# Norms of the rounds: fp32r matmuls, and inverse roots on four token columns

## What was changed

The norm of rounds (k > 1) is summed by two fp32r matmuls, of a high part that ScalarE copies out and a low part that GpSimd subtracts, in place of one fp32 matmul. One row of the sums is copied, turned into 128x4 by DMA, its inverse root is guessed by VectorE and improved by GpSimd there, and it goes to DRAM and back to all 128 partitions. The second tile of a round has buffers of its own; its squares come at (1, 13) to (1, 16) and its sum at (1, 22), where they were at (2, 4) to (2, 10) and (2, 14). The diff, with context cut:

```diff
--- before.py
+++ after.py
@@ -277,9 +277,12 @@
...
 MADE_AT = [19 + i * 16 // NPROD for i in range(NPROD)]
 SUMS_BEFORE = (2, 5, 9)
-SQUARE_STEP = (((0, 22), (0, 24), (0, 27)), ((2, 4), (2, 5), (2, 10)))
-NORM_STEP = ((1, 5), (2, 14))
-NORM_X = ((2, 0), (3, 6))
+SQUARE_STEP = (((0, 22), (0, 24), (0, 27)), ((1, 13), (1, 14), (1, 16)))
+SPLIT_SQUARES = ((0, 28), (1, 18))
+NORM_STEP = ((1, 5), (1, 22))
+NORM_X = ((2, 0), (3, 8))
+GUESS = ((1, 15), (2, 9))
+TURN = (6 + 2, 2 * 6)
@@ -526,18 +529,28 @@
...
         norm_room1 = over("norm_room1", [P, 2, TOK], F32, "chunk_in", (FREED - 2) * TOK)
...
+        AFTER_ROOM = (2 * FREED + 3) * TOK
+        second_sum = over("second_sum", [P, TOK], F32, "chunk_in", AFTER_ROOM)
+        second_square = over("second_square", [P, TOK], F32, "chunk_in", AFTER_ROOM + TOK + P)
         def norm_of(k):
...
             if k == 1:
-                return norm_room1[:, 0, :], norm_room1[:, 1, :], None
-            return norm_room[:, 0, :], norm_room[:, 1, :], half_mean[:, :]
+                return norm_room1[:, 0, :], norm_room1[:, 1, :]
+            if k % 2:
+                return second_sum[:, :], second_square[:, :]
+            return norm_room[:, 0, :], norm_room[:, 1, :]
...
             return half_mean[:, k * 12:k * 12 + 12].rearrange("p (x j) -> p x j", x=3)
...
-        ones = over("ones", [P, P], F32, "pow_nat")
+        ones = over("ones", [P, P], F32R, "chunk_in", AFTER_ROOM + TOK)
+        squares_hi = (over("squares_hi0", [P, TOK], F32R, "chunk_in", (2 * FREED + 1) * TOK),
+                      over("squares_hi1", [P, TOK], F32R, "chunk_in", AFTER_ROOM + TOK + P))
+        squares_lo = (over("squares_lo0", [P, TOK], F32R, "chunk_in", 2 * FREED * TOK),
+                      over("squares_lo1", [P, TOK], F32R, "chunk_in", AFTER_ROOM))
@@ -685,7 +698,8 @@
...
         powers_done = sem("powers_done")
         sq_added = [sem("sq_added0"), sem("sq_added1")]
-        norm_step = sem("norm_step")
+        squares_hi_done = sem("squares_hi_done")
+        squares_lo_done = sem("squares_lo_done")
         down2_lo_dve = sem("down2_lo_dve")
@@ -711,6 +725,9 @@
...
         inverse_stored = sem("inverse_stored")
         inverse_in = [sem("inverse_in0"), sem("inverse_in1")]
+        turned_later = sem("turned_later")
+        guess_step = sem("guess_step")
+        inverse_later = [sem("inverse_later0"), sem("inverse_later1")]
         k_weighed = sem("k_weighed")
@@ -843,6 +860,17 @@
...
                 sp.wait_ge(inverse_stored, 16 * (k + 1))
                 sp.dma_start(norm_of(k)[0], inverse_dram[k].unsqueeze(0).broadcast_to([P, TOK])).then_inc(inverse_in[k], 16)
+            def turn_later(k):
+                sp.wait_ge(row_copied, k + 1)
+                sp.dma_start(turned(k)[:, 0, :], norm_of(k)[1][0:1, :].rearrange("o (p j) -> o p j", j=TOK // P))\
+                  .then_inc(turned_later, 16)
+            def spread_later(k):
+                sp.wait_ge(newton, 12 * (k - 1))
+                sp.dma_start(inverse_dram[k].rearrange("(p j) -> p j", j=TOK // P), turned(k)[:, 1, :]).then_inc(inverse_stored, 16)
+                sp.wait_ge(inverse_stored, 16 * (k + 1))
+                sp.dma_start(norm_of(k)[0], inverse_dram[k].unsqueeze(0).broadcast_to([P, TOK])).then_inc(inverse_later[k % 2], 16)
@@ -933,10 +961,16 @@
...
                         load_x2(2 * r + 2)
                         load_x2(2 * r + 3)
+                    for n in range(2):
+                        if g % GROUPS == TURN[n] and r + 1 < ROUNDS:
+                            turn_later(2 * r + 2 + n)
                     if r and g % GROUPS == 8:
...
                     elif g == 8:
                         store(LAST)
+                    for n in range(2):
+                        if g % GROUPS == TURN[n] and r + 1 < ROUNDS:
+                            spread_later(2 * r + 2 + n)
                     if g + RING < ROUNDS * GROUPS:
@@ -1211,8 +1245,14 @@
...
                 elif k > 1:
...
-                    pe.wait_ge(part_added, adds(k // 2 - 1, k % 2, STEPS - 1))
-                nc.tensor.matmul(place, ones[:, :], norm_of(k)[0], start=True, stop=True).then_inc(norm_summed, 1)
+                    pe.wait_ge(part_added, adds(k // 2 - 1, 0, STEPS - 1))
+                if k < 2:
+                    nc.tensor.matmul(place, ones[:, :].bitcast(F32), norm_of(k)[0], start=True, stop=True).then_inc(norm_summed, 1)
+                    return
+                pe.wait_ge(squares_lo_done, k - 1)
+                nc.tensor.matmul(place, ones[:, :], squares_hi[k % 2][:, :], start=True, stop=False, skip_group_check=True)
+                nc.tensor.matmul(place, ones[:, :], squares_lo[k % 2][:, :], start=False, stop=True, skip_group_check=True)\
+                  .then_inc(norm_summed, 1)
@@ -1240,9 +1280,9 @@
...
                         if q > 1:
                             pe.wait_ge(part_added, adds(r, q - 2, STEPS - 1))
-                            if r + 1 < ROUNDS and q - 2 < 2:
-                                pe.wait_ge(norm_step, (2 * r + q - 2) * 3 + 1)
+                            if r + 1 < ROUNDS and q == 2:
+                                pe.wait_ge(row_copied, 2 * r + 4)
                         elif r == 0:
@@ -1361,7 +1401,10 @@
...
                                 down_part(LAST, FT - LATE + i // KT, i % KT)
                         if r + 1 < ROUNDS and (q, s) in NORM_STEP:
-                            norm(2 * r + 2 + q - 1, bank[BANKS[r][q][4]])
+                            n = NORM_STEP.index((q, s))
+                            if n:
+                                pe.wait_ge(row_copied, 2 * r + 3)
+                            norm(2 * r + 2 + n, bank[BANKS[r][1][4]])
                 for n, q, m in BETWEEN:
@@ -1466,18 +1509,24 @@
...
             def copy_row(k):
                 act.wait_ge(norm_summed, k + 1)
-                nc.scalar.activation(norm_of(k)[1][0:1, :], bank[6 + k][0:1, :], ACT.Copy).then_inc(row_copied, 1)
+                place = bank[6 + k] if k < 2 else bank[BANKS[k // 2 - 1][1][4]]
+                nc.scalar.activation(norm_of(k)[1][0:1, :], place[0:1, :], ACT.Copy).then_inc(row_copied, 1)
...
                     act.wait_ge(x2_loaded[k % 2], 16 * (k // 2 + 1))
                     if k > 1:
-                        act.wait_ge(x_normed, k * KT)
+                        act.wait_ge(x_normed, k // 2 * 2 * KT)
                     else:
...
                     act.wait_ge(sq_added[k % 2], k // 2 * 2 + 1)
                 nc.scalar.activation(norm_of(k)[1 if kt else 0], x2_in[k % 2][:, kt, :], ACT.Square).then_inc(squared[k % 2], 1)
+            def split_squares(k):
+                act.wait_ge(sq_added[k % 2], k // 2 * 2 + 2)
+                nc.scalar.activation(squares_hi[k % 2][:, :], norm_of(k)[0], ACT.Copy).then_inc(squares_hi_done, 1)
@@ -1626,6 +1675,9 @@
...
                         if s < COPIES:
                             copy_part(r, q, s)
+                        for n in range(2):
+                            if r + 1 < ROUNDS and NORM_STEP[n] == (q, s - 1):
+                                copy_row(2 * r + 2 + n)
                         for out in SILU_AT:
@@ -1639,6 +1691,8 @@
...
                                 if r + 1 < ROUNDS and SQUARE_STEP[n][kt] == (q, s):
                                     square(2 * r + 2 + n, kt)
+                            if r + 1 < ROUNDS and (q, s) == SPLIT_SQUARES[n]:
+                                split_squares(2 * r + 2 + n)
                         for m in range(KT):
@@ -1862,18 +1916,16 @@
...
                 last.then_inc(inverse_done, 1)
...
-            def norm(k):
-                def chain(ins, n):
-                    ins.then_inc(norm_step, 1)
-                    dve.wait_ge(norm_step, 3 * (k - 2) + n)
-                a, b, half = norm_of(k)
-                dve.wait_ge(norm_summed, k + 1)
-                chain(nc.vector.tensor_scalar(half, bank[BANKS[k // 2 - 1][1 + k % 2][4]], 0.5 / DM, 0.5e-6, ALU.mult, ALU.add), 1)
-                chain(nc.vector.tensor_scalar(a.bitcast(I32), half.bitcast(I32), 1, None, ALU.logical_shift_right), 2)
-                chain(nc.vector.tensor_scalar(a.bitcast(I32), a.bitcast(I32), -1.0, float(0x5F3759DF - 0x400000), ALU.mult, ALU.add), 3)
+            def guess(k):
+                half, y = turned(k)[:, 0, :], turned(k)[:, 1, :]
+                dve.wait_ge(turned_later, 16 * (k - 1))
+                nc.vector.tensor_scalar(half, half, 0.5 / DM, 0.5e-6, ALU.mult, ALU.add).then_inc(guess_step, 1)
+                dve.wait_ge(guess_step, 3 * (k - 2) + 1)
+                nc.vector.tensor_scalar(y.bitcast(I32), half.bitcast(I32), 1, None, ALU.logical_shift_right).then_inc(guess_step, 1)
+                dve.wait_ge(guess_step, 3 * (k - 2) + 2)
+                nc.vector.tensor_scalar(y.bitcast(I32), y.bitcast(I32), -1.0, float(0x5F3759DF - 0x400000), ALU.mult, ALU.add)\
+                  .then_inc(guess_step, 1)
@@ -1881,7 +1933,7 @@
...
```

(59 more changed lines are left out.)

## What the kernel has to compute

```python
def _moe_ref(x, w_gate, w_val, w_out):
    g = x @ w_gate                       # 384 -> 1536
    silu = g * (1.0 / (1.0 + np.exp(-g)))
    val = x @ w_val
    return (silu * val @ w_out).astype(np.float32)

def _moe2_ref(x, w_gate, w_val, w_out, rms_g):
    rms = np.sqrt(np.mean(x * x, axis=-1, keepdims=True) + 1e-06)
    xn = x / rms * rms_g
    ...                                  # then as _moe_ref

def reference(**kwargs):
    attn_out = _attn_ref(**attn_kwargs)
    x = np.ascontiguousarray(attn_out.transpose(0, 2, 1, 3)).reshape(B * S, H * D)
    x = _moe_ref(x=x, **moe_kwargs)
    return _moe2_ref(x=x, **moe2_kwargs)
```

## Baseline

| | us |
|---|---|
| median of 3 runs | 969.92 (968.3 to 974.41) |
| profiled execution | 971.32, span 969.4 |
| TensorE matmuls busy | 952.1 (98%) |
| VectorE, GpSimd, ScalarE busy | 666.4, 550.8, 404.9 |
| TensorE idle before the second norm's matmul, waiting for GpSimd's sum of squares | 0.20 (round 0), 0.23 (round 1) |
| TensorE busy from 640 to 700, 700 to 760, 760 to 820 | 59.40, 59.77, 59.32 of 60.00 |

### Profiler output for the unedited kernel

The page is one execution under the profiler, slowest core; times in us unless marked ns, Lnnn a source line. Parts: engine busy times, 40 slices in busy tenths (PEclk is TensorE's granted clock), DMA queues, the critical chain, the costliest instruction groups (busy, mean ns, idle before and its releaser), DMA issues.

```text
span 969.4 us, 23925 instructions
## 1 busy us (share of the span) xinstructions
PE 952.1 (98%) x9432; PEld 790.0 (81%) x9432; DVE 666.4 (69%) x1074; ACT 404.9 (42%) x853; POOL 550.8 (57%) x441
## 2 busy tenths in 40 slices
PE   7989999999999999999999999999999999999998
PEld 4989998888888888888888888778888778888887
DVE  5886767586767756675415977788677799567670
ACT  5544343334433433443442545445533346344423
POOL 7897876666666565466142406688516788211134
PEclk9999999999999999999999999999999999999999
DMA  7744343444434343533243446343155341344201
GB/s 237 269 148 156 119 157 128 154 146 175 159 120 153 135 153 109 186 134 120 79 158 74 161 154 213 127 163 109 57 204 181 124 163 55 106 178 162 82 1 66
DMA packets 51359, 135.12 MB, mean 139 GB/s; under 512 B 7408, under 2 KB 10928, under 8 KB 51248
## 3 DMA queue, kind: packets, MB, share of 16 engines
q1 hardware_dynamic: 51248, 133.58, 40.1%
HBM read 107.30 MB, written 25.17 MB: 137 GB/s over the span
## 4 chain that ended last, share of the span: by engine, by line
PE 85%; POOL 7%; issue 4%; DVE 2%; DMA 1%; ACT 1%; SPq 0%; DVEq 0%; POOLq 0%; ACTq 0%
PE ps_down L955 8%; PE ps_down L956 7%; PE ps_down L957 7%; PE ps_val L955 6%; PE ps_val L956 6%; PE ps_val L957 6%; PE ps_gate L955 6%; PE ps_gate L957 6%; PE ps_gate L956 6%; PE ps_level L1064 4%; PE ps_level L1269 3%; PE ps_level L1270 3%; PE ps_level L1271 3%; PE ps_val L1269 1%; PE ps_val L1270 1%
## 5 line engine op out<-in xcount | busy, mean ns | idle before, releaser
L2075 POOL TENSOR_TENSOR h_lo<-h_raw,h_hi 128x512 fp32r<-128x512 f32 (+1 forms) x84 | 111.9, 1333 | 203.9 <-ACT h_hi L1387 195.1
L955 PE MATMUL ps_down<-h_hi,down_hi 128*128 128x512 f32 (+1 forms) x360 | 135.5, 376 | 0.8 <-POOL h_lo L2075 0.8
L956 PE MATMUL ps_down<-h_hi,down_lo 128*128 128x512 f32 (+1 forms) x360 | 132.6, 368 | 0.0
L957 PE MATMUL ps_down<-h_lo,down_hi 128*128 128x512 f32 (+1 forms) x360 | 132.5, 368 | 0.0
L1674 DVE TENSOR_TENSOR h_raw<-h_raw,ps_val 128x512 f32<-128x512 f32 (+1 forms) x84 | 51.1, 608 | 88.8 <-PE ps_val L957 86.4
L1387 ACT ACTIVATE h_hi<-h_raw 128x512 fp32r<-128x512 f32 (+1 forms) x84 | 48.0, 571 | 137.8 <-DVE h_raw L1674 137.7
L955 PE MATMUL ps_gate<-x_hi,up_weights 128*128 128x512 f32 (+1 forms) x252 | 94.2, 374 | 0.0
L955 PE MATMUL ps_val<-x_hi,up_weights 128*128 128x512 f32 (+1 forms) x249 | 90.4, 363 | 1.7 <-ACT y_last L1433 1.7
L957 PE MATMUL ps_gate<-x_lo,up_weights 128*128 128x512 f32 (+1 forms) x252 | 91.2, 362 | 0.0
L956 PE MATMUL ps_gate<-x_hi,up_weights 128*128 128x512 f32 (+1 forms) x252 | 91.2, 362 | 0.0
L956 PE MATMUL ps_val<-x_hi,up_weights 128*128 128x512 f32 (+1 forms) x249 | 89.9, 361 | 0.0
(11 more groups left out here) (298 smaller groups left out, 2372.1 us busy)
## 6 DMA issues: line engine op xcount, KB each, us to landing
ring<-sums_dram SPq DMA_DIRECT2D x72, 640.0 KB, 4.9
r_block<-in_r_blk_dram SPq DMA_DIRECT2D x22, 768.0 KB, 4.8
chunk_in<-in_a_t_dram SPq DMA_DIRECT2D x24, 512.0 KB, 3.6
chunk_in<-in_a_n_dram SPq DMA_DIRECT2D x22, 384.0 KB, 4.5
sums_dram<-sum_lo SPq DMA_DIRECT2D x24, 320.0 KB, 3.0
staging<-in_weights_dram SPq DMA_DIRECT2D x18, 384.0 KB, 4.1
raw<-in_blocks_dram SPq DMA_DIRECT2D x8, 576.0 KB, 5.8
sums_dram<-sum_hi SPq DMA_DIRECT2D x12, 320.0 KB, 2.5
```

The source lines that it names most:

```text
L955: nc.tensor.matmul(dst, w_hi, x_h, start=first, stop=False)
L956: nc.tensor.matmul(dst, w_lo, x_h, start=False, stop=False)
L957: return nc.tensor.matmul(dst, w_hi, x_l, start=False, stop=last)
L2075: nc.gpsimd.tensor_tensor(h_lo[:, f % 3, 0:WIDTH[t]], h_raw[:, f % 2, 0:WIDTH[t]], h_hi[:, f % 3, 0:WIDTH[t]].bitcast(F32), ALU.subtract). ...
```

## Timing with the edit

Change in run time: +0.9%.

| | us |
|---|---|
| changed kernel, median of 6 runs | 978.83 (977.68 to 981.06) |
| kernel before, beside it | 971.25 (968.3 to 974.41) |
| ratio | 1.009, 95% interval 1.007 to 1.0111 |
| profiled execution | 979.29, span 977.5 (before: 971.32, span 969.4) |

The change makes the kernel slower, by 7.6 us between the medians (6.8 to 10.8 by the interval of the ratio). In the page of the changed kernel, parts 1 and 2, GpSimd (POOL) has lost 44 us of its 550.8; TensorE has the same number of matmul records, but in one slice in which the granted clock (PEclk) was 9 it now is 8, and its busy share falls from 98% to 97%.

The account below looks back on a forecast made before the run. TensorE, busy for 98% of the span, was taken as the bound. 969.9 - 2.1 saved + 8 of standing gave about 976 us, with a little taken off for a possibly shorter chain: 975.5, range 969 to 979.5.

Parts of the forecast that it names:

- the work taken from GpSimd: In the norms, twelve 128x512 passes each become four-column passes; worth nothing by itself, since GpSimd and VectorE have slack.
- The length of the chain: Before each round's second norm: GpSimd free at about 603.1 us, then 5.4 us of passes, low part ready at 608.5.
- One stand: Ahead of each round's second norm, TensorE, done with step (1, 22) at 604.66, waits about 4 us.
- The step that failed: At the second norms, TensorE's standing in two rounds was priced at 8 us in all and not caught up.
- The saving: On TensorE, four norms at 0.46 us for 0.87 save 1.7; two 0.2 us waits before second norms go: 2.1 together.
- A change within 1%: For the whole kernel's time: chance 0.85, against 0.01 for faster and 0.14 for slower by over 1%.
- The way to the other side: On GpSimd, passes little over 0.1 us and a prompt guess shrink the standstill below the saving: 968.5 us; no separate chance.

## Looking back

### Why the prediction was right in its direction, and where it fell short

**Main cause.** The changed kernel is slower, 978.83 us against 971.25, because GpSimd runs the first tile's twelve small Newton passes ahead of the additions of the second tile's squares, and TensorE, which sets the pace, stands for it twice in each of two rounds: 2.15 + 2.18 and 2.14 + 2.17, 8.7 us in all. Behind each pair its clock is halved for a while, 5.2 us more. With GpSimd's two pieces of work in the other order and nothing else changed the kernel took 967.51 us, 11.3 less, and was faster than the kernel before (ratio 0.9968, interval 0.995 to 0.9986).

**What bounds the kernel.** In the forecast it was said that TensorE sets the pace and that the work taken from GpSimd is worth nothing by itself. That held nearly: GpSimd lost 44 us, the kernel won none of it directly. But lighter GpSimd work did help VectorE, see below.

**The length of the chain.** The forecast had GpSimd free at 603.1 us and the low part ready at 608.5 on the clock of the trace before, with TensorE standing about 4 us a round, 8 in all. Measured, in round 0 and put back by the 1.5 us that this execution was ahead: 603.7 and 609.0, with 4.33 of standing a round, 8.7 in all. The twelve passes were put at 0.2 to 0.25 us each; they took 0.20 but started 0.28 apart, which is the 0.6 us. The three passes behind them took 602.26 to 607.55, 5.3 us for a forecast 5.4. The forecast also called the second norm's place eight steps earlier; from (2, 14) to (1, 22) it is twenty-two. Its sum did not use that number.

**Where TensorE stands.** One stand was forecast, ahead of the second norm. There are two of equal length. The first is a step earlier, since ScalarE works through its list in order: its third square waited 7.20 us for GpSimd's first addition, and the SiLU that frees a PSUM bank for step (1, 22) stood behind it. With the second norm moved four steps later, only this stand remained (2.14 us) and the kernel took 971.39 us. The sum of the standing was hardly harmed by this, as both waits hang on the same chain; but that there are two stands bears on the next step.

**The step that failed: the clock.** The forecast priced a stand at its length, 8 us, and had no term for what follows it. Behind the stands the granted clock is 0.50 for over 5 us in each round, the 1.2 GHz level in place of 2.4, and 512-column matmuls start 0.43 us apart: in round 0 that is 5.61 us for thirteen, where 2.95 is usual, so 2.7 us lost, and in round 1 2.5 us. That is 5.2 us which the sum lacked. It was shown by filling the stands with unread matmuls: the waits ended when they had, the clock stayed at 1.00 in the same stretch, and the kernel took 973.9 us, 4.9 less. The rival, that ring loads at 254 GB/s slowed TensorE, fell with it: DMA still moved 197 GB/s there. The Trainium skill, "TensorE: Matmul & The Clock Gate", Part 1, has the array's clock throttled to 1.2 GHz by default and released to 2.4 by activity. The trace agrees: 0.50 behind the stands, 1.00 where they were filled. The same part gives 426.7 ns between cold 512-column matmuls, and 0.43 us was measured here; its 215.7 ns warm stands against 0.23 here.

**The saving, sized too small.** The forecast took 2.1 us off for TensorE. Two fp32r matmuls start 0.23 us apart and cost 0.46 in place of 0.87, as forecast. But the second norm of each round had cost more than 0.87 before: with its wait and the slow start behind it, 624.06 to 625.85 is 1.79 us for two usual distances of 0.23, so 1.33. That makes 0.41 + 0.87 = 1.3 a round, 2.6 in all, where the forecast had 0.41 + 0.41 + 0.2. TensorE's timeline of the kernel before:

```profile
624.06 0.39 PE L1271 MATMUL ps_level<-x_sum_lo,ring 128*128 128x512 f32 x1
624.65 1.12 PE L1215 MATMUL ps_gate<-norm_room,ones 128*128 128x512 f32 x2 [0.20 <-POOL norm_room L2142]
...
625.85 0.39 PE L1270 MATMUL ps_val<-x_sum_hi,ring 128*128 128x512 f32 x1
...
652.21 0.50 PE L1269 MATMUL ps_val<-x_sum_hi,ring 128*128 128x512 f32 x1 [0.37 <-DVE h_second L1933]
...
653.41 0.50 PE L1269 MATMUL ps_level<-x_sum_hi,ring 128*128 128x512 f32 x1 [0.23 <-DVE room_d L1933]
```

Two waits at steps (3, 14) and (3, 15), which the forecast didn't look at, went as well in each round: the last two of these rows, 0.53 and 0.40 us longer than the usual distance. One of 0.40 came in their place at (2, 15), at 630.34 in round 0 of the changed kernel, so the gain is the 0.53. The waits that went were for VectorE. Beside GpSimd's large passes, two of its SBUF-only additions took 1.78 us each, as VectorE's timeline of the kernel before shows:

```profile
643.85 1.78 DVE L1943 TENSOR_TENSOR room_a<-room_a,room_b 128x512 f32<-128x512 f32 x1
645.55 1.78 DVE L1943 TENSOR_TENSOR h_second<-h_second,room_b 128x512 f32<-128x512 f32 x1
```

In the changed kernel, where GpSimd is idle there, the same additions take 0.69:

```profile
647.60 0.69 DVE L1995 TENSOR_TENSOR room_a<-room_a,room_b 128x512 f32<-128x512 f32 x1
648.20 0.69 DVE L1995 TENSOR_TENSOR h_second<-h_second,room_b 128x512 f32<-128x512 f32 x1
```

That this is why the waits went is read from the two traces; no run isolates it.

**The sum.** Stands 8.7, clock 5.2, norms -2.6, which is 11.3; the two rounds' stretches grew by 5.1 + 4.5 = 9.6 us, so about 1.7 came back, 1.3 of it through the wait of 0.53 (0.63 with the slow start behind it) that went in each round, the rest through shorter pauses. The part ahead of the rounds took off 1.5 in the profiled execution, and the spans differ by 8.1; the medians differ by 7.6. The forecast of 975.5 was 5.6 over the median known then. That it came as near as it did is luck: a missed cost (5.2) stands against savings of 4.3 us where the forecast had 2.1, and against a first part that happened to be short. The measured 978.83 lies in the upper part of its range of 969 to 979.5. A change within 1% was thought likely (0.85) and the ratio is 1.009, but its interval reaches 1.0111. It is the clock's share that carried it there: with the stands filled the ratio was 1.0039. The way to the other side, small passes at little over 0.1 us, did not come: they took 0.28 from start to start.

**What is not settled.** Why the changed kernel with GpSimd's other order is 3 us faster than the kernel before was not isolated. In its profiled execution, the slowest of its ten, the two rounds are only 0.9 us shorter than before. Its granted clock averages 0.9968 over its runs, against 0.9960 for the kernel before beside it; the difference is 0.0008 of 970 us, so by estimate about 0.8 of the 3 us is clock. It isn't the fp32r matmuls by themselves: with one fp32 matmul again it took 968.07 us, against 967.51, no measurable difference, and in its one profiled execution the two rounds are 3.1 us shorter than before.

### What to carry to other kernels

When work is moved earlier on an engine that runs its list in order, follow its whole chain across the engines and look at what stands ahead of it on each list: small passes that are not urgent, put ahead of large ones that TensorE waits for, cost 11.3 us here, and turning the two round gained them. Price a stand of TensorE at its length and add what the clock may take behind it, here 2.5 to 2.7 us for two stands of 2.2 and, for a single one, 1.6 us in one case of two. Where a stand can't be removed, unread matmuls in it can keep the clock, which was worth 4.9 us here; that repairs the clock and not the wait.

### What the runs showed of the hardware that was not expected

- The clock fell behind two stands of 2.15 and 2.18 us with one step between them, in both rounds. Behind a single stand of 2.14 us it fell in one round (0.51 from 740.0 to 743.5 us) and not in the other, of the same execution.
- VectorE's additions with both operands in SBUF took 1.78 us beside GpSimd's large passes and 0.69 without. It also goes the other way: in the changed kernel four such additions from 621.72 us on took 0.69 each, and GpSimd's one pass beside them 3.28 us in place of 1.3. Even four-column passes are held up: those of the guess took 0.17 us in round 0's second triple and 1.22 in its third, beside two GpSimd passes of 2.54 together, as the timelines of the changed kernel show:

```profile
598.58 0.17 DVE L1925 TENSOR_SCALAR half_mean<-half_mean 128x4 int32<-128x4 int32 x1
...
625.43 1.22 DVE L1925 TENSOR_SCALAR half_mean<-half_mean 128x4 int32<-128x4 int32 x1
626.68 1.22 DVE L1927 TENSOR_SCALAR half_mean<-half_mean 128x4 int32<-128x4 int32 x1
```

```profile
625.33 2.54 POOL L2145 TENSOR_TENSOR h_lo<-h_raw,h_hi 128x512 fp32r<-128x512 f32 x2
```

The Trainium skill, "Advanced Engine Details and Errata", section "Mode Summary", says that VectorE's second SBUF port is shared with GpSimd and that GpSimd instructions and two-port VectorE instructions block each other. The guess's passes are `tensor_scalar`, which the same page's "Instruction Support" table gives a two-port mode, and for them the trace agrees: 1.22 us against 0.17. The additions are `tensor_tensor`, which that table gives none, so this rule doesn't account for their 1.78 us against 0.69. Whether the port is the reason was tested for neither.

- A GpSimd pass over four columns takes 0.20 us and a chain of them advances by 0.28 us a pass, so twelve cost 3.2 us, as much as two and a half passes over 512 columns (1.27 each).
